# Three-layer network: four early attention units instead of five, weights in column blocks, and the activation from a clip, a relu and a square

### What is the reference?

```python
out_up = repeat(softmax_attention(mean4(q), mean4(k), mean4(v)), 4)
out_local = softmax_attention over |i - j| < 4
x = (out_up + out_local), heads joined          # 2304 x 512
h = x @ w_in                                    # 512 x 2048
g = where(h >= 1, h, where(h <= -1, 0, (h + 1) ** 2 / 4))
x = g @ w_out                                   # 2048 x 512
# experts: greedy assignment by logits x @ w_gate, 288 tokens each
out[mask_e] = maximum(x[mask_e] @ w1[e], 0) @ w2[e]
```

### What was edited?

- EARLY is 4. Unit 4 is still turned, and its scores and exponentials computed, beside unit 3; its transposes of the probabilities and its output matmuls are in steps 1 and 2 of chunk 0. Units 5 and 6 follow in the same chunk, and each chunk after it carries the same units as before.
- A piece of w_in is a block of 256 columns of all rows instead of 1024 columns of 128 rows, and is loaded in four runs of 1 KB for each partition. Piece 7 of w_in is loaded twelfth. Seven pieces are split before chunk 0 and nine in it (eight and eight before).
- In the early loop VectorE splits the first piece of a unit ahead of the copy of its transposed probabilities, and the next unit's mask comes ahead of the second piece.
- g = ((c + 1) / 2)^2 + relu(h - 1) with c = clip(h, -1, 1): VectorE clips from PSUM, ScalarE computes relu(h - 1) from PSUM and the square in place, VectorE adds in the next step and computes the low part of g one step later than before, which puts the low part of the last block behind the split of the next chunk's x.

```diff
-EARLY = 5
-MIXED = (UNITS - EARLY) // 2
+EARLY = 4
+MIXED = (UNITS - EARLY - 3) // 2 + 1
 PIECE = 1024
 SLOTS = 4
 WCOLS = (DM * FF + FF * DM) // 128
 ALL = WCOLS // PIECE
 INNER = DM * FF // 128 // PIECE
-EARLY_PIECES = [(1, 2), (3, 4), (5,), (6,), (7,)]
-SLOT_OF = [m % SLOTS for m in range(INNER)] + [(0, 2, 1)[m % 3] for m in range(ALL - INNER)]
-LOADS_BEFORE = [SLOT_OF[:m].count(SLOT_OF[m]) for m in range(ALL)]
+ORDER = [0, 1, 2, 3, 4, 5, 6, 8, 9, 10, 11, 7, 12, 13, 14, 15]
+EARLY_PIECES = [(1, 2), (3, 4), (5,), (6,)]
+CHUNK_PIECES = {0: 7, 2: 8, 4: 9, 6: 10, 7: 11, 8: 12, 10: 13, 12: 14, 14: 15}
+SLOT_OF = [i % SLOTS for i in range(7)] + [i % 3 for i in range(ALL - 7)]
+LOADS_BEFORE = [SLOT_OF[:i].count(SLOT_OF[i]) for i in range(ALL)]
...
-        win = [w[:, 0:KC * FF].rearrange("p (k f) -> p k f", k=KC) for w in W]
+        win = [w[:, 0:KC * FF].rearrange("p (j k f) -> p j k f", k=KC, f=PIECE // KC) for w in W]
...
-        m_sb = scratch[:, 3, 0:2 * CT].rearrange("p (a t) -> p a t", a=2)
-        b_sb = scratch[:, 3, 2 * CT:4 * CT].rearrange("p (a t) -> p a t", a=2)
+        c_sb = scratch[:, 3, 0:2 * CT].rearrange("p (a t) -> p a t", a=2)
+        r_sb = scratch[:, 3, 2 * CT:4 * CT].rearrange("p (a t) -> p a t", a=2)
         xs = [sb(f"xs{s}", [128, KC, CT], F32R) for s in range(2)]
-        one = sb("one", [128, 1])
-        a_sb = sb("a_sb", [128, 2, CT])
+        minus = sb("minus", [128, 1])
+        half = sb("half", [128, 1])
...
+        PLAN = [dict(turn=1, scores=3, turn_p=7, out=8), dict(turn=9, scores=11, turn_p=15, out=16)]
+        FIRST_PLAN = [dict(turn=None, scores=None, turn_p=1, out=2), dict(turn=3, scores=5, turn_p=9, out=10),
+                      dict(turn=11, scores=12, turn_p=16, out=17)]
...
-            n = unit_of(c, 0)[0]
+            n = 2 * c + EARLY + 1
             for s in range(STEPS):
                 if s < FC:
                     if s == 0:
                         pe.wait_ge(xs_lo, KC * c + KC)
-                    pe.wait_ge(a_ready, FC * c + s + 1)
+                    if first and s % 2 == 0:
+                        pe.wait_ge(piece_lo, ORDER.index(s // 2) + 1)
+                    pe.wait_ge(r_ready, FC * c + s + 1)
                     for kk in range(KC):
-                        r = pe_halves(pe, H[s % 2][:, 0:CT], win, xs, lambda w: w[:, kk, s * 128:(s + 1) * 128],
+                        r = pe_halves(pe, H[s % 2][:, 0:CT], win, xs, lambda w: w[:, s // 2, kk, s % 2 * 128:(s % 2 + 1) * 128],
                                       lambda x: x[:, kk, :], kk == 0, kk == KC - 1)
                     r.then_inc(h_ready, 1)
                 f = s - LAG
                 if f >= 0:
                     if first and f % 2 == 0:
-                        pe.wait_ge(piece_lo, INNER + f // 2 + 1)
-                    pe.wait_ge(glo_ready, FC * c + f + 1)
+                        pe.wait_ge(piece_lo, ORDER.index(INNER + f // 2) + 1)
+                    pe.wait_ge(glo_ready, FC * c + f + 3)
...
-                    act.wait_ge(h_ready, FC * c + s + 1)
-                    act.wait_ge(b_ready, FC * c + s + 1)
-                    act.activation(a_sb[:, s % 2, :], H[s % 2][:, 0:CT], ACT.Relu, bias=one[:, :]).then_inc(a_ready, 1)
+                    act.wait_ge(c_ready, FC * c + s + 1)
+                    act.wait_ge(g_ready, FC * c + s + 1)
+                    act.activation(r_sb[:, s % 2, :], H[s % 2][:, 0:CT], ACT.Relu, bias=minus[:, :]).then_inc(r_ready, 1)
+                    act.activation(c_sb[:, s % 2, :], c_sb[:, s % 2, :], ACT.Square, bias=half[:, :], scale=0.5).then_inc(q_ready, 1)
                 f = s - 1
                 if 0 <= f < FC:
                     act.wait_ge(g_ready, FC * c + f + 3)
                     if f >= RING:
                         act.wait_ge(g_used, (FC - 1) * c + f - RING + 1)
                     act.activation(g[0][:, f % RING, :], g_sb[:, f % 2, :], ACT.Copy).then_inc(ghi_ready, 1)
-                if first and s in PIECE_STEPS:
-                    act_piece(act, INNER + PIECE_STEPS.index(s))
+                if first and s in CHUNK_PIECES:
+                    act_piece(act, CHUNK_PIECES[s])
...
-                    a = a_sb[:, s % 2, :]
-                    dve.wait_ge(a_ready, FC * c + s + 3)
+                    dve.wait_ge(h_ready, FC * c + s + 1)
                     dve.wait_ge(g_ready, FC * c + s + 1)
-
-                    dve.tensor_scalar(m_sb[:, s % 2, :], a, 0.5, 1.0, ALU.mult, ALU.min).then_inc(m_ready, 1)
-                    dve.wait_ge(m_ready, FC * c + s + 1)
-                    dve.tensor_tensor(b_sb[:, s % 2, :], a, m_sb[:, s % 2, :], ALU.subtract).then_inc(b_ready, 1)
-                    dve.wait_ge(b_ready, FC * c + s + 3)
-                    dve.tensor_tensor(g_sb[:, s % 2, :], m_sb[:, s % 2, :], b_sb[:, s % 2, :], ALU.mult).then_inc(g_ready, 1)
+                    dve.tensor_scalar(c_sb[:, s % 2, :], H[s % 2][:, 0:CT], -1.0, 1.0, ALU.max, ALU.min).then_inc(c_ready, 1)
                 f = s - 1
+                if 0 <= f < FC:
+                    dve.wait_ge(q_ready, FC * c + f + 1)
+                    dve.wait_ge(glo_ready, FC * c + f + 1)
+                    dve.tensor_tensor(g_sb[:, f % 2, :], c_sb[:, f % 2, :], r_sb[:, f % 2, :], ALU.add).then_inc(g_ready, 1)
+                f = s - 2
                 if 0 <= f < FC:
                     dve.wait_ge(ghi_ready, FC * c + f + 1)
                     dve.tensor_tensor(g[1][:, f % RING, :], g_sb[:, f % 2, :], g[0][:, f % RING, :].bitcast(F32),
                                       ALU.subtract).then_inc(glo_ready, 1)
-                if first and s in PIECE_STEPS:
-                    dve_piece(dve, INNER + PIECE_STEPS.index(s))
+                if first and s in CHUNK_PIECES:
+                    dve_piece(dve, CHUNK_PIECES[s])
...
-                def load_piece(m):
-                    j = SLOT_OF[m]
-                    if m < KC * FF // PIECE:
-                        k, f = m * PIECE // FF, m * PIECE % FF
-                        sp.dma_start(scratch[:, j, :], w_in[k * 128:(k + 1) * 128, f:f + PIECE]).then_inc(piece_loaded[j], 16)
+                def load_piece(i):
+                    m, j = ORDER[i], SLOT_OF[i]
+                    if LOADS_BEFORE[i]:
+                        sp.wait_ge(piece_lo, max(p for p in range(i) if SLOT_OF[p] == j) + 1)
+                    if m < INNER:
+                        f = PIECE // KC
+                        sp.dma_start(scratch[:, j, :].rearrange("p (k f) -> p k f", k=KC),
+                                     w_in[:, m * f:(m + 1) * f].rearrange("(k p) f -> p k f", p=128)).then_inc(piece_loaded[j], 16)
                     else:
-                        row = (m - KC * FF // PIECE) * PIECE // DM * 128
+                        row = (m - INNER) * PIECE // DM * 128
...
-                    for m, freed in ((4, 0), (5, 1)) if n == 0 else ((6, 2),) if n == 1 else ((7, 3), (8, 4)) if n == 2 else ((10, 5),) if n == 3 else ((9, 6),):
-                        sp.wait_ge(piece_lo, freed + 1)
-                        load_piece(m)
+                    sp.wait_ge(heads_turned, 2 * n + 4)
+                    load_qk(sp, n + 2)
+                    for i in ((4, 5), (6,), (7,), (8,))[n]:
+                        load_piece(i)
...
+                load_piece(9)
+                next_vd(EARLY)
+                load_piece(10)
+                next_vw(EARLY, EARLY % 2)
+                store_next_x(EARLY)
+                load_piece(11)
+                next_qk(EARLY + 1)
+                load_piece(12)
+                load_piece(13)
+                next_vd(EARLY + 1)
+                load_piece(14)
+                load_piece(15)
+                next_vw(EARLY + 1, (EARLY + 1) % 2)
+                store_next_x(EARLY + 1)
+                next_qk(EARLY + 2)
+                sp.wait_ge(xT_stored, 16 * EARLY + 16)
+                sp.wait_ge(piece_lo, 15)
                 load_x(0)
-                unit(0, 1)
+                next_vd(EARLY + 2)
+                next_vw(EARLY + 2, EARLY % 2)
+                store_next_x(EARLY + 2)
...
                     if n:
                         act_od(act, n - 1, other)
                     act_exp(act, n)
-                    if n < EARLY - 1:
-                        act_qT(act, n + 1, other)
+                    act_qT(act, n + 1, other)
                     act_expd(act, n, T)
                     if n:
                         act_first_x(act, n - 1)
                     act_piece(act, EARLY_PIECES[n][0])
                     act_pT(act, n, T)
+                    for i in EARLY_PIECES[n][1:]:
+                        act_piece(act, i)
                     act_pdT(act, n, T)
-                    for m in EARLY_PIECES[n][1:]:
-                        act_piece(act, m)
                 act_od(act, EARLY - 1, AT[(EARLY - 1) % 2])
-                act_chunk(act, 0, 2, first=True)
+                act_exp(act, EARLY)
+                act_first_x(act, EARLY - 1)
```

(120 more changed lines are left out.)

40 lines of the change are left out of this document (11 added, 29 removed).

### What did one profiled run look like?

How to read it: one execution, slowest core, us unless ns; L and a number is a source line. 1 busy time by engine, 2 the same in 40 slices (tenths; PEclk the granted TensorE clock), 3 DMA queues, 4 the chain that set the end, 5 groups by cost and what they waited for, 6 DMA issues and landing times. The chain is left out here.

```text
span 932.5 us, 20961 instructions
## 1 busy us (share of the span) xinstructions
PE 839.9 (90%) x7622; PEld 760.4 (82%) x7622; DVE 592.6 (64%) x1570; ACT 351.2 (38%) x855; POOL 312.5 (34%) x323
## 2 busy tenths in 40 slices
PE   5869899999999999999999999628998998899995
PEld 4758788888888888888999999518887888888895
DVE  4777888767867777785555555476675664656520
ACT  3544443333333433433223232113435444354361
POOL 5451122112202211120000000117667677676781
PEclk9988999989999989999999999858999999999998
DMA  7885322321321323201101000033551533515520
GB/s 177 205 198 134 113 64 81 80 67 31 87 75 38 69 80 72 65 2 36 46 1 45 0 23 1 24 105 117 192 203 55 205 132 124 205 30 201 182 77 26
DMA packets 97316, 85.48 MB, mean 92 GB/s; under 512 B 64752, under 2 KB 68848, under 8 KB 97264
## 3 DMA queue, kind: packets, MB, share of 16 engines
q1 hardware_dynamic: 94192, 75.34, 27.2%
q0 software_dynamic: 3072, 9.44, 3.3%
HBM read 70.60 MB, written 14.16 MB: 91 GB/s over the span
## 5 line engine op out<-in xcount | busy, mean ns | idle before, releaser
L465 PE MATMUL PS<-xs,W 128*128 128x256 f32 x1728 | 244.5, 294 | 0.0
L465 PEld LDWEIGHTS PS<-xs,W 128*128 128x128 f32 x1728 | 233.6, 199 | 11.2 <-issue 3.7
L465 PE MATMUL PS<-W,g 128*128 128x512 f32 x864 | 222.1, 395 | 1.5 <-DVE g L590 1.5
L465 PEld LDWEIGHTS PS<-W,g 128*128 128x128 f32 x864 | 153.7, 188 | 29.6 <-DVE g L590 1.8
L557 ACT ACTIVATE a_sb<-PS,one 128x256 f32<-128x256 f32 x144 | 68.4, 475 | 248.3 <-PE PS L465 248.2
L582 DVE TENSOR_SCALAR scratch<-a_sb 128x256 f32<-128x256 f32 x144 | 54.5, 378 | 101.7 <-ACT a_sb L557 99.5
L385 POOL TENSOR_TENSOR P<-P,top 128x640 f32<-128x640 f32 x16 | 21.1, 1317 | 263.0 <-DVE top L343 263.0
L1286 POOL TENSOR_TENSOR w1s<-w1r,w1s 128x512 fp32r<-128x512 f32 x64 | 80.9, 1284 | 38.2 <-ACT w1s L1198 38.0
L1302 POOL TENSOR_TENSOR w2s<-w2r,w2s 128x512 fp32r<-128x512 f32 x64 | 81.2, 1286 | 20.6 <-ACT w2s L1222 20.4
L1128 PE MATMUL PS<-exs,w1s 128*128 128x288 f32 x256 | 82.7, 323 | 3.6 <-DVE ehs L1251 3.6
L1128 PE MATMUL PS<-ehs,w2s 128*128 128x288 f32 x256 | 81.2, 317 | 1.1 <-POOL w2s L1302 1.1
(11 more groups left out here) (168 smaller groups left out, 1395.5 us busy)
## 6 DMA issues: line engine op xcount, KB each, us to landing
w1r<-in_moe_w SPq DMA_DIRECT2D x16, 1024.0 KB, 5.9
w2r<-in_moe_w SPq DMA_DIRECT2D x16, 1024.0 KB
qn<-in_q SPq DMA_DIRECT2D x32, 144.0 KB, 4.0
kn<-in_k SPq DMA_DIRECT2D x32, 144.0 KB, 4.4
vd<-in_v SPq DMA_DIRECT2D x16, 288.0 KB
xt<-xT SPq DMA_DIRECT2D x16, 288.0 KB, 2.3
y<-scratch SPq DMA_DIRECT2D x18, 256.0 KB, 2.2
vw<-in_v SPq DMA_DIRECT2D x68, 64.0 KB, 2.4
```

The costliest lines, as they stand in the source:

```text
L465: r = pe.matmul(psum, wsel(w[i]), xsel(x[j]), start=first and t == 0, stop=last and t == 2)
```

### How long did it take before?

| | before |
|---|---|
| median of 3 runs | 933.44 us (931.01 to 934.63) |
| profiled execution | 934.58 us, span 932.5 us |
| PE busy | 839.9 us, 90% |
| DVE busy | 592.6 us, 64% |
| ACT busy | 351.2 us, 38% |
| POOL busy | 312.5 us, 34% |

### What was expected?

The prediction took TensorE to bound the kernel from about 75 to 600 us, and summed 933.4 - 9 (start) + 4 (unit 4) - 2 (clock) + 2.5 (low part) + 1 (loads) = 930 us, range 925.0 to 936.0.

### Faster or slower?

The edit cost 0.55% of the run time.

The changed kernel takes 939.11 us (median of 41 runs, 934.27 to 948.64) against 934.63 us (930.93 to 939.12) for the kernel before beside it. The ratio is 1.0055, with a 95% interval of 1.0039 to 1.0071: it is slower by half a per cent. One of the 41 runs, that of 948.64 us, is over 1.5% above the fastest and is left out of the ratio.

The account below looks back on a forecast made before the run.

Parts of the forecast that it names:

- VectorE has room and that is worth nothing: Across the kernel: the new activation takes less VectorE time, but this was counted as no gain.
- The rival: Chunk 0 and chunk ends: TensorE waits over 1 us more each, giving 939 us; slower by over 0.5% had chance 0.12.
- The start of the dense layer: First matmul of chunk 0: at 64.3 us instead of 73.38 us, 9 us earlier, waiting for unit 3 alone and its columns' split.
- The rest of unit 4: Chunk 0: unit 4's transposes and output matmuls move there and cost about 4 us.
- The clock: First dense matmuls: a shorter gap ahead of them gives back some 2 us of the low granted clock.
- The last low part behind the split of x: End of each of eight chunks: TensorE waits 0.3 us for the last low part of g, 2.5 us together.
- The finer loads: Weight loads at high DMA share: four runs of 1 KB instead of one of 4 KB may cost 1 us.
- TensorE busy in nine tenths or more of every slice from 75 us on: From about 75 to 600 us: TensorE bounds the kernel, busy in nine tenths or more of every slice.

### Why was the prediction wrong?

The forecast was 930 us, faster by 0.4%, with a range of 925 to 936 us; the changed kernel took 939.1 us, 0.5% slower than before.

**The step that failed.** The forecast said: "The activation takes less VectorE time, but VectorE has room and that is worth nothing." It weighed the new activation by busy time. Its cost is a wait between two queues, and it falls in chunk 0, for which the sum held 4 us for the moved rest of unit 4 and no wait. There each engine also splits nine weight pieces: ScalarE copies the high part and VectorE, in the same step, subtracts. With the old activation VectorE had a min, a subtraction, a multiplication and a low part to do while ScalarE copied. With the new one ScalarE has relu, square and copy of g to do behind VectorE's clip before it reaches the piece, and VectorE only an add and a low part, so VectorE stands still: 13.7 us in eight waits, where the kernel before had none. The next step's clip and low part stand behind that in VectorE's queue, TensorE waits 10.3 us for low parts (1.5 us before), and its granted clock in chunk 0 was 0.88, against 0.96. Chunk 0 grew from 64.1 to 82.3 us, by 18.2 us: the new activation alone, put into the kernel before, made it 12.1 us longer, the fuller chunk alone, with the old activation, 3.6 us, and the remaining 2.5 us need both.

**This is the main cause, and it is shown.** With VectorE's split of each piece put one step later in chunk 0, and nothing else changed, the kernel took 926.3 us instead of 939.1 us: VectorE's wait for the copies went to nothing and chunk 0 to 66.6 us. With the old activation put back the change took 929.7 us, and the new activation alone, in the kernel before, took 942.2 us. Since the new activation with the hand-over moved (926.3 us) is not slower than the old one (929.7 us), the loss lay in the hand-over and not in the activation's work. In these traces an instruction that waits delays all that stand behind it in its engine's queue, however much idle time the engine has in sum. The Trainium skill, in "TensorE: Matmul & The Clock Gate", section "Architectural detail: the array is 16× 32×32, not 1× 128×128", says that ScalarE's and VectorE's queues are strictly first in, first out; the trace agrees, since one changed place in VectorE's queue was worth 12.8 us.

**The rival came true, and was priced by accident.** The forecast's strongest way to the other side was that nine pieces, three units and an activation that needs VectorE before PSUM is free meet in chunk 0, and that TensorE waits there and at each chunk's end by over 1 us more than counted, which gave 939 us. It named the right chunk and the activation, and the number is that measured, but that is luck. With three units and nine pieces and the old activation chunk 0 took 67.7 us, and with two units, eight pieces and the new activation 76.2 us, so the fullness counts for little. TensorE waited for low parts of g and not for PSUM. And the loss was not spread over the chunks: chunk 0 lost 18.2 us, and chunks 1 to 8 together gained 6.3 us.

**The start of the dense layer.** Forecast at 64.3 us, 9 us earlier; it came at 70.7 us. This is a second step that failed. The wait behind unit 3, from its xT to the first dense matmul, was sized nearly right (1.4 us forecast, 1.9 us measured), but unit 3's own end was taken from the kernel before. The change also moves a split of weights ahead of a copy in the early loop. The split then runs against GpSimd's multiplication of the pooled probabilities, which takes 2.37 us instead of 1.24 us in units 1 to 3 of the changed kernel and holds up the transposes. Stretches at half clock came on top, as they do in some executions with either order. With the old order put back (and the later split kept) the first dense matmul started at 64.6 us instead of 68.4 us, and the kernel fell from 926.3 to 919.5 us. So the 9 us were there. Of the 6.1 us between 70.7 and 64.6 us about 3.4 us are by estimate the three longer multiplications (3 x 1.13 us), and the rest goes with the clock (0.84 in this stage, 1.00 with the old order). The description of the change names this reordering; the forecast gave it no price.

**The rest of unit 4, 4 us in chunk 0:** about right. With the old activation put back chunk 0 took 67.7 us against 64.1 us before, 3.6 us more, with this rest and the ninth piece in it; with the new activation and the later split it took 66.6 us, 2.5 us more. It was not measured by itself.

**The clock, 2 us back at the start:** about 0.9 us came. The first 24 dense matmuls took 4.61 us instead of 5.47 us, and the granted clock of the first 10 us was 0.83 instead of 0.74. Over the first 20 us it was lower than before (0.74 against 0.87), and 0.91 with the later split and the old early order. A larger return came elsewhere, unforeseen: chunks 1 to 8 took 448.5 us instead of 454.8 us, with a granted clock of 0.99 to 1.00 instead of 0.97. The new activation alone, in the kernel before, does the same (448.5 us), and with the old activation put back into the changed kernel they took 452.3 us at 0.97 to 0.98. Why the clock falls less is open.

**The last low part behind the split of x, 2.5 us:** right in size. With it put ahead (and the later split kept) chunks 1 to 8 took 444.6 us instead of 447.5 us, and the kernel 923.7 us instead of 926.3 us, a difference that its few runs don't clear of noise. In the changed kernel TensorE's wait for it is recorded at the end of chunks 5 to 7 only, with 0.18 to 0.25 us each.

**The finer loads, 1 us:** nothing that can be measured. In the kernel before they alone gave 934.65 us beside 933.98 us, ratio 0.9999 (0.9977 to 1.0021, that is 2 us either way).

**TensorE busy in nine tenths or more of every slice from 75 us on:** not quite. The fifth slice (93 to 117 us), which lies in chunk 0, is at eight tenths. So the one chunk where TensorE was not quite full already was the one that lost.

### What carries over to other kernels?

When work moves from one engine to another, write out both queues for one step at its fullest place and look at who reaches the shared job first; busy shares don't show it. A hand-over between two engines within the same step costs the difference of their queues each time (here 13.7 us in eight times), and putting the second half one step later cost nothing here, since the result wasn't needed yet. A reordering that looks harmless needs a price as well: look at which engine works at the same moment, and on whose result the next one waits.

### What did the runs show of the hardware?

- A VectorE tensor_tensor of 128 x 1024 (1.21 us) and a GpSimd tensor_tensor of 72 x 576 (1.24 us), both with their inputs in SBUF, take turns where they overlap. In units 1 to 3 of the changed kernel the split's row starts 0.15 us behind GpSimd's, and the GpSimd one took 2.37 us. With the old early order the split starts later, and the GpSimd one took 1.24 us in units 1 to 3 of all four such kernels. The Trainium skill, in "SBUF — State Buffer", section "SBUF: two separate sides", calls the port pair of the two an exclusive lock that is held for a whole instruction. The trace agrees in the size, since 2.37 us is nearly the sum. By the page the one that starts first gets the pair; in the trace GpSimd's row starts first and is the one held up, but rows of that engine are rough. The rows' starts don't settle it either: in the changed kernel with the old activation, unit 3's rows also start 0.15 us apart, and there GpSimd took 1.24 us and VectorE 2.17 us.
- TensorE's granted clock in the dense layer went with the activation. Chunks 1 to 8 ran at 0.97 in the kernel before, at 0.97 with the finer loads alone and at 0.97 and 0.98 in the changed kernel with the old activation, and at 0.99 to 1.00 in all five kernels with the new activation. With two levels, 2.4 and 1.2 GHz, 0.97 means 6% of the time at 1.2 GHz, or 27 us of 455 us. In the kernel before the falls come in chunks 2 to 7, 6 to 8 us behind the end of the chunk ahead, where TensorE has just turned y and computed the logits with small matmuls. Chunk 1, without a fall, took 60.9 us there, and chunks 2 to 4, with one each, 62.3 to 63.8 us; in the changed kernel chunks 2 to 4 took 61.5 us without a fall. With the old activation TensorE also waits there for VectorE's copy of yT (2.2 us in 8 waits); in chunks 1 to 8 of the changed kernel it doesn't. That this wait makes the clock fall was not tried.
